# Products of kb and a: one batch at a time in place of two together

### What is the reference?

```python
def _attn_ref(r, k, v, w, a, b):            # each 4 x 8 x 768 x 40, fp32
    B, H, S, D = r.shape
    state = np.zeros((B, H, D, D), dtype=np.float32)
    for t in range(S):
        y[:, :, t] = np.einsum('bhd,bhde->bhe', rt, state)
        Sa = np.einsum('bhde,bhe->bhd', state, at)
        state_decay = state * wt[:, :, None, :] - np.einsum('bhd,bhe->bhde', Sa, bt)
        state = state_decay + np.einsum('bhd,bhe->bhde', vt, kt)
    return y
# then x = _moe_ref(y as B x S x 320, ...), and _moe2_ref(x, ...) is the output
```

### What does the change do?

Each product of `kb_t` and `a_t` took both batches of a row half together: 128 loaded columns (two batches of 64) and 64 streamed (two of 32). Only the blocks where both come from the same batch are read afterwards. Now each batch has a product of its own, with 64 loaded and 32 streamed columns, whose result goes to its own half of the partitions.

```diff
                     for c2 in range(2):
                         for j in range(4):
-                            for bi in range(2):
+                            for be, bi in SIDES:
                                 rows = slice(bi * HP, bi * HP + D)
-                                last = pe.matmul(p1[:, bi, (c2 * 4 + j) * 2 * C:(c2 * 4 + j + 1) * 2 * C],
-                                                 kb_t[rows, c2, j, :], a_t[rows, u % RA, j, :, c2, :], start=True, stop=True)
+                                at = (c2 * 4 + j) * 2 * C + be * C
+                                last = pe.matmul(p1[be * HP:(be + 1) * HP, bi, at:at + C], kb_t[rows, c2, j, be * HP:(be + 1) * HP],
+                                                 a_t[rows, u % RA, j, be, c2, :], start=True, stop=True)
                     last.then_inc(g_full, 1)
```

### What did one profiled run look like?

One profiled execution on the slowest core, in us unless ns is written; L12 is line 12 of the kernel. 1 busy time (PEld: TensorE's weight loads), 2 busy tenths in 40 slices (PEclk: granted clock), 3 DMA queues, 4 the chain that ended last, 5 costly groups with the idle time before them and its releaser, 6 DMA issues.

```text
span 841.2 us, 27176 instructions
## 1 busy us (share of the span) xinstructions
PE 775.2 (92%) x11941; PEld 718.9 (85%) x11941; DVE 533.7 (63%) x802; ACT 395.4 (47%) x545; POOL 297.0 (35%) x548
## 2 busy tenths in 40 slices
PE   4766998999999897988898999999999999999998
PEld 4666887888888786777788999999999999999998
DVE  5985676776877664343458479524785347753485
ACT  2223434444354344454455177711877127661285
POOL 5188883681870888850011200202003020030200
PEclk9988988999999999898999999999999999999999
DMA  8996755766666557346160010100101001100001
GB/s 113 142 138 97 125 98 113 134 106 124 111 118 111 91 121 139 67 94 152 37 200 1 1 39 19 48 1 1 38 22 46 1 1 38 51 16 1 1 1 47
DMA packets 242977, 58.93 MB, mean 70 GB/s; under 512 B 229392, under 2 KB 239020, under 8 KB 242860
## 3 DMA queue, kind: packets, MB, share of 16 engines
q1 hardware_dynamic: 195148, 48.34, 29.4%
q10 hardware_dynamic: 47712, 8.85, 6.6%
HBM read 43.01 MB, written 14.16 MB: 68 GB/s over the span
## 4 chain that ended last, share of the span: by engine, by line
PE 49%; POOL 27%; DMA 8%; SPq 6%; issue 5%; DVE 3%; ACT 2%; ACTq 0%; POOLq 0%; DVEq 0%
PE p L1118 42%; POOL t_pair L501 8%; POOL t_half L498 8%; POOL t_half L501 5%; POOL prod L498 5%; PE p L1210 3%; SPq L412 2%; PE p L759 1%; SPq L286 1%; DMA t_pair<-m_scratch 1%; DMA stage<-in_moe_w_sg_dram 1%; SPq L318 1%; DMA t_pair<-m_more 1%; DMA t_scratch<-t_pair 1%; SPq L377 1%
## 5 line engine op out<-in xcount | busy, mean ns | idle before, releaser
L1433 POOL TENSOR_TENSOR big<-stage,big 128x1024 fp32r<-128x1024 f32 x12 | 28.7, 2396 | 251.0 <-DVE stage L1373 251.0
L1118 PE MATMUL p<-xs,w 128*128 128x384 f32 x560 | 110.1, 335 | 0.0
L1118 PE MATMUL p<-wsg_hi,big 128*128 128x384 f32 x384 | 98.5, 335 | 2.2 <-ACT stage L1272 1.8
L1118 PEld LDWEIGHTS p<-xs,w 128*128 128x128 f32 x560 | 98.5, 188 | 0.3
L498 POOL TENSOR_TENSOR t_half<-t_pair 128x30 f32<-128x30 f32 (+14 forms) x120 | 67.6, 563 | 69.5 <-DMA t_pair<-m_more 40.5
L1118 PE MATMUL p<-wo,big 128*128 128x320 f32 x576 | 87.3, 309 | 0.0
L1118 PEld LDWEIGHTS p<-wo,big 128*128 128x128 f32 x576 | 85.3, 188 | 1.2 <-issue 1.2
L501 POOL TENSOR_TENSOR t_pair<-t_pair,t_half 128x30 f32<-128x30 f32 (+14 forms) x120 | 69.1, 576 | 9.4
L1118 PEld LDWEIGHTS p<-wsg_hi,big 128*128 128x128 f32 x384 | 69.6, 188 | 3.1 <-ACT stage L1272 2.5
L535 ACT ACTIVATE x_sb<-p 32x320 f32<-32x320 f32 x48 | 20.5, 427 | 109.5 <-PE p L825 108.9
L1282 ACT ACTIVATE big<-tmp 128x768 fp32r<-128x768 f32 x16 | 13.6, 848 | 95.5 <-DVE tmp L1393 95.5
(11 more groups left out here) (158 smaller groups left out, 1713.5 us busy)
## 6 DMA issues: line engine op xcount, KB each, us to landing
raw_r<-in_r_dram SPq DMA_DIRECT2D x48, 80.0 KB, 3.4
x_scratch<-y_t ACTq DMA_DIRECT2D x48, 80.0 KB
vp<-in_v_dram SPq DMA_DIRECT2D x88, 40.0 KB, 2.5
out_dram<-stage SPq DMA_DIRECT2D x11, 320.0 KB, 2.3
stage<-in_moe_w_sg_dram SPq DMA_DIRECT2D x6, 384.0 KB, 4.3
tmp<-x_scratch SPq DMA_DIRECT2D x3, 768.0 KB, 4.4
raw_b<-in_b_dram SPq DMA_DIRECT2D x24, 80.0 KB
stage<-in_b_dram SPq DMA_DIRECT2D x20, 80.0 KB, 3.0
```

The lines of the kernel that those rows point to most:

```text
L1118: last = pe.matmul(out_of(p, half), l, r, start=step == 0 and first, stop=step == steps - 1 and not part)
L1433: pool.tensor_tensor(dst, src, hi.bitcast(F32), ALU.subtract).then_inc(sem_, 1)
```

### What were the times without the change?

| | before |
|---|---|
| median of 3 runs | 843.47 us (839.23 to 845.03) |
| profiled execution, its own time | 842.96 us |
| span in the trace | 841.2 us |
| granted TensorE clock, mean | 0.961 of full speed |
| TensorE matmul busy | 775.2 us, 92% |
| VectorE / ScalarE / GpSimd busy | 533.7 / 395.4 / 297.0 us |
| chain that ended last | PE 49%, POOL 27%, DMA 8%, SyncE's queue 6% |

### What was predicted before the run?

Before 318 us a matmul-free loop of GpSimd, DMA and SyncE, nearly level with TensorE, was taken to bound the kernel. Of TensorE's 19 to 29 us saving only 2 us were taken off: 841.5 us, between 832 and 846.

### Faster or slower?

Slower: a run takes 1.2% more time than it did.

| | before | after |
|---|---|---|
| median, 16 runs each | 844.86 us (835.91 to 850.66) | 852.99 us (848.16 to 860.77) |
| ratio, 95% interval | | 1.0124 (1.0100 to 1.0149) |
| profiled execution, its own time | 842.96 us | 851.57 us |
| span in the trace | 841.2 us | 849.8 us |
| granted TensorE clock, mean | 0.961 | 0.956 |

The change makes the kernel slower by 1.2% (interval 1.0 to 1.5%). Four lines of the page after: the span, the busy time of the engines, the queue that carries instructions (packets, MB, share), and the chain that ended last.

A forecast was written before the change was run, and what follows sets the result against it.

The forecast's parts named there:

- The price of the products: TensorE's new products before 318 us: 1536 at 13 to 20 ns, 20 to 31 us against 49.7 us, saving 19 to 29 us.
- the sum: TensorE's forecast saving of 19 to 29 us, spread as about 1 us a unit, 4 us a set of four units.
- The path: Before 318 us: the loop without matmuls stands at 58.3 us over four units, so hardly any TensorE saving reaches the end.
- a loop of GpSimd, DMA and SyncE: Before 318 us: set stored at 191.70, next loaded at 205.93 and stored at 250.01 us; 58.3 us for four units.
- Where the saving was to go: In the attention part: the 4 us a set turn up as longer waits of the t_sb products, 7.7 us in all before.
- The strongest rival in the prediction: TensorE decides when kb·a results are ready; GpSimd's waits shrink 4 us in each of three sets: 831 us; faster by over 1%: 0.22.

### Why was the prediction wrong?

The kernel is slower at a ratio of 1.0124 (medians 852.99 against 844.86 us), where 841.5 us, 2 us less than before, was forecast.

**The main cause: the change adds instructions, and TensorE uses them up faster than they are brought to it, so the array time that they save does not come back as time.** Twelve steps of TensorE in the middle of the attention part take 186.3 us (145.95 to 332.27) where they took 178.8 us (143.94 to 322.74). The products in them are down from 24.9 to 15.3 us of busy time, 9.7 us saved. Time in which TensorE does nothing is up from 9.6 to 22.9 us, 13.4 us lost, and its other work takes 3.8 us longer. Together that is 7.5 us. Most of the added idle time is pauses in the middle of groups that end 1.1 to 1.7 us behind the transfer of an instruction packet: 14.6 us of them from 140 to 330 us, 3.6 us before. 100 packets of 16 kB hold the instructions, 94 before, and their starts are never less than 3.37 us apart in that stretch.

Why there are pauses although the packets come every 4.6 us on average (4.8 us before) can be estimated from rows of the trace. The change adds 1536 instructions and six packets, so a packet holds 256: 128 matmuls with their weight loads. The 64 y products and the 64 new ones, which follow each other, take 0.81 and 1.14 us, so a packet of them is used up in about 2 us, faster than two packets ever followed each other. Before, the y products were followed by 32 slower instructions of 2.00 us. By this estimate it is the burst that runs dry, not the average; but to part the burst by 0.5 us of slow transposes left the issue idle as it was, 32.6 us from 92 to 430 us against 32.5 us.

The Trainium skill, "Runtime: NRT & Kernel Launch", section "Instruction fetch mechanics", says that a sequencer fetches its instructions by a DMA queue of its own, in blocks of 16 KiB or 256 instructions, and that crossing into the next block is mostly hidden. The sizes agree with the trace (1.64 MB in 100 packets, six packets more for 1536 instructions); that it is mostly hidden does not hold in this stretch, by the 14.6 us of pauses.

The runs, each by the same twelve steps (matmul instructions recorded in them, busy time of TensorE, time of the steps; the last column is the kernel's ratio to the one before):

| | matmuls | busy us | steps us | ratio |
|---|---|---|---|---|
| before | 4737 | 169.2 | 178.8 | |
| half of the new products left out | 4737 | 155.1 | 178.2 | 1.0012 |
| the change | 5120 | 163.4 | 186.3 | 1.0124 |
| the change, vp transposes in two blocks | 5121 | 162.7 | 183.9 | 1.0106 |
| the change, 64 streamed columns in place of 32 | 5119 | 165.1 | 189.2 | 1.0117 |
| the change, slow transposes spread among quick products | 5120 | 185.8 | 189.7 | 1.0327 |
| before, with half of the old products issued twice | 4927 | 183.7 | 193.9 | 1.0150 |

As long as TensorE has no more work than before (the first five rows), the time goes with the number of instructions: 14 us of work less at the same number changes nothing, and 8% more of them make the steps 3 to 6% longer at 4 to 7 us less work. The last two rows show that more work makes them longer too. That the added instructions make the kernel slower is shown by these runs, and that the pauses are bound to the packets is shown by the trace. How the cost divides is not: the kernel with half of the products has 12.1 us of the same pauses from 140 to 330 us at the time of before. It also has 8 us less work in twelve steps than the change, so what that run took back cannot be put down to the number alone. No run took the pauses away at an unchanged price; spreading the slow transposes among the quick products took them down to 2.0 us, but it cost 1.8 us a step by itself and the kernel took 864.29 us.

The rival, a clock that falls because the array has less to do, may carry a part of it, but not the whole. For it: over all 16 runs the changed kernel had a mean granted clock of 0.949, where 20 runs of the kernel before had 0.963, and in the twelve steps TensorE stood at the half clock for 25.9 us where it was 21.4 us, which may be why its other work took 3.8 us longer. Against it: with the vp transposes in two blocks it stood there for 19.6 us, less than before, and the twelve steps still took 5.1 us longer; and the kernel with half of the new products had a mean clock of 0.954 over its runs and took no longer than the one before. What share of the 1.2% the clock has, no run shows.

Point by point:

- The price of the products: 20 to 31 us were forecast for the new ones and 19 to 29 us saved; they measured 31.5 us, 18.2 us saved. Nearly right. But the sum took this for what TensorE saves, 4 us in four units. What the added instructions would wait for was put at nothing, without a reason; it measured 13.4 us of added idle time in twelve steps, against 9.7 us saved.
- The path, and this is the step that failed: the prediction took a loop of GpSimd, DMA and SyncE, with no matmul in it, to set the time, so that a change of TensorE's time could hardly reach the end. But SyncE, which is in that loop, waits for TensorE as well: before the loads of r and v, and before it stores the masked products `n_t`, which VectorE makes from TensorE's results (the engine waits listed for VectorE in this stretch are all for TensorE). Before the change these waits came to 13.8 us from 140 to 330 us, more than the 7.6 us for GpSimd's eliminated sets. After it they came to 26.5 us, and those for the sets to 2.0 us: the later TensorE now held the queue up, and no longer GpSimd. In the twelve steps all of an added time of TensorE came out: 14.5 us more busy time, by repeated products, made twelve steps 15.0 us longer.
- What holds of that step: a faster TensorE gains nothing. With 32 us of product work removed the time stayed at ratio 1.0012.
- Where the saving was to go: into 4 us a set of longer waits for `t_sb`, which stood at 7.7 us. They did not grow; they were 5.3 us. The saving went into pauses for instructions.
- The same path in the drain, the last steps of the attention, shows how a chain of waits can mislead. It names POOL from 336 us up to the store at 356.70 us. SyncE's queue shows another order, before the change and then after it:

```profile
351.53 1.28 SPq L313 DMA_DIRECT2D raw_r<-in_r_dram  x2
353.31 2.71 SPq L318 DMA_DIRECT2D vp<-in_v_dram  x4
356.11 1.26 SPq L402 DMA_DIRECT2D t_scratch<-t_half  x2
```

```profile
360.62 1.28 SPq L313 DMA_DIRECT2D raw_r<-in_r_dram  x2
362.40 2.60 SPq L318 DMA_DIRECT2D vp<-in_v_dram  x4
365.10 1.26 SPq L402 DMA_DIRECT2D t_scratch<-t_half  x2
```

GpSimd had finished that set long before, here the last instruction of its elimination in either trace:

```profile
341.27 0.31 POOL L509 MEMSET t_half<- 64x16 f32 x2
```

```profile
342.81 0.30 POOL L509 MEMSET t_half<- 64x16 f32 x2
```

The set was ready at 341.6 and 343.1 us. SyncE came to its store at 356.1 and 365.1 us, straight behind the loads of r and v, and those wait for TensorE's transposes (the vp transposes before the change end at 353.3 us, and the load of v is issued at 353.31). GpSimd's delay of 1.5 us became TensorE's delay of 9.0 us at this point, and the span is 8.6 us longer. With half of the new products left out the same store was issued at 355.8 us. That is how a late TensorE reaches the end: SyncE issues in program order, and its steps also wait for TensorE.

- The strongest rival in the prediction was that TensorE decides when the results are ready; it was counted only as a gain, of 4 us a set, to 831 us. That TensorE does decide in part was right; that it could then come late was not thought of.

### What carries over to other kernels?

A split of products into smaller ones on parts of the array is paid for in instructions: where a run of quick ones, 13 to 21 ns each, already gives pauses in the middle of groups ("issue"), count the instructions added beside the array time saved. Check such pauses against the packets of the instruction queue before forecasting a gain. And when the chain of waits names an engine just ahead of an in-order queue, look at what that queue issued right before: the engine may have been done for 15 us.

### What did the runs show of the hardware?

- Of two forms of the same product, 64 loaded columns with 64 or with 32 streamed ones, 1536 instructions cost 32.4 and 31.5 us. The Trainium skill, "TensorEngine Tiling (Array Packing)", section "Instruction Overhead", says that very short streams take as long as those of about 60 columns; the two rows agree roughly, with 1536 instructions of either at about 21 ns each.
- Changing between one full-array transpose and eight instructions on quarters of the array, 15 changes in a step, took 3.62 us for work that takes 1.79 us in two blocks: by an estimate from this one step, about 0.12 us a change.
- Instruction packets of 16 kB never started less than 3.32 us apart in the middle of the attention part, in any of the eight kernels, and the 16 pauses counted after the change end 1.3 to 1.6 us behind the end of a packet's transfer.
